# Second spectral stage on columns folded a second time: four 98-column products side by side in one PSUM bank

### What is the reference?

```python
x = moe(attention(q, k, v, beta))     # (B=4, S=768, DM=384)
X = np.fft.fft(x, axis=1)             # along the 768 positions
X = np.fft.fft(X, axis=2)             # along the 384 columns
u = x + np.real(X).astype(np.float32)
mu = np.mean(u, axis=-1, keepdims=True)
var = np.mean((u - mu) ** 2, axis=-1, keepdims=True)
un = (u - mu) / np.sqrt(var + 1e-06)
ch = np.maximum(un @ w_ch1, 0.0) @ w_ch2      # 384 -> 1536 -> 384
return u + ch
```

### Which lines change?

The 193 folded columns are folded a second time, about their own middle, into 97 even and 96 odd ones. Each of the four parts of A's result is then contracted with a table of only 98 columns (cosines and sines, even and odd output columns apart), and the four products land side by side in one bank, each on its own and not summed in PSUM. ScalarE copies the sine half of the bank to SBUF; VectorE forms the difference (the tile) and the sum (the mirror tile) with the even and odd columns interleaved, and adds both to x in a low and a high part. One product M gives a tile and its mirror together; position 384, which has no tile of its own, is a product of one row (M 0), placed into row 0 of the mirror tile by two copies. The GpSimd copies go. The second fold adds two instructions on 576 columns and two on one row. The column table shrinks from 4 x 388 to 4 x 98 columns and is staged in one piece, not two. The tensor `row_r` grows from 33 to 128 partitions.

```diff
@@ -117,12 +118,11 @@
     ang = 2 * np.pi * ((d * e) % DM) / DM
     cos, sin = np.cos(ang), np.sin(ang)
     sin[:, 0] = sin[:, ED - 1] = 0.0
-    tab_d = np.zeros((C, 4, 2 * EP), np.float64)
-    for n, rows in enumerate((range(0, 97), range(97, ED), range(1, 97), range(97, ED - 1))):
-        r = list(rows)
-        left, right = (cos[r], cos[r]) if n < 2 else (-sin[r], sin[r])
-        tab_d[:len(r), n, 0:ED] = left
-        tab_d[:len(r), n, EP:EP + ED] = right
+    tab_d = np.zeros((C, 4, QW), np.float64)
+    for n, (table, parity) in enumerate(((cos, 0), (cos, 1), (sin, 1), (sin, 0))):
+        lo, hi = D_PART[n][2:4]
+        part = table[lo:hi, parity::2]
+        tab_d[:hi - lo, n, 0:part.shape[1]] = part
     return {"c_dft_s": tab_s.astype(np.float32).reshape(C, -1).copy(),
             "c_dft_d": tab_d.astype(np.float32).reshape(C, -1).copy()}
 
@@ -130,10 +130,9 @@
 LAYERS = 2
 N_ITEMS = LAYERS * B
 N_CHUNKS = 2 * FT // 2
-A_PART = ((0, 97, EW), (97, ED, EW), (ED, ED + 96, HALF), (ED + 96, DM, HALF))
-K_ROWS = [hi - lo for lo, hi, _ in A_PART]
-M_PART = ((0, (0,)), (0, (3,)), (C, (1, 4)), (2 * C, (2, 5)))
-M_OF = {t: n for n, (_, tiles) in enumerate(M_PART) for t in tiles}
+D_PART = ((0, 0, 0, QE, EW), (0, 1, 0, QD, EW), (1, 0, 1, QE, HALF), (1, 1, 1, QD, HALF))
+K_ROWS = [hi - lo for _, _, lo, hi, _ in D_PART]
+M_AT = (0, 1, 3, 2)
 T_COLS = ST * 4 * RANK
 
 
@@ -421,6 +426,27 @@
     def x_tiles(n):
         at = n % B * DM
         return x_sb[:].rearrange("p (c n) -> p c n", c=ST)[:, :, at:at + DM]
+
+    def x_pair(n, m):
+
+        at = n % B * DM
+        return x_sb[:].rearrange("p (a c n) -> p a c n", a=2, c=HT)[:, :, m, at:at + DM]
+
+    def two_parts(ap):
+
+        return ap.rearrange("p t (b w) -> p t b w", b=3)[:, :, 0::2, 0:QE]
+
+    def row_parts(ap):
+
+        return ap[:].rearrange("p (b w) -> p b w", b=3)[:, 0::2, 0:QE]
+
+    def by_parity(bank, which):
+
+        return bank[:, 2 * QW * which:2 * QW * (which + 1)].rearrange("p (two i) -> p two i", two=2)
+
+    def in_order(ap):
+
+        return ap.rearrange("p (i two) -> p two i", two=2)
 
     def tile(n, half, t):
 
@@ -729,13 +754,6 @@
             for at in (0, 32):
                 nc.gpsimd.memset(tr_r[at:at + 1, 1:ES:2].bitcast(F32), -2.0).then_inc(m_zero, 1)
             pool.wait_ge(m_zero, 4)
-            for n in range(B, N_ITEMS):
-                pool.wait_ge(m_sfree, USE["A", n, 1] + 1)
-                for dst, src in ((a3_h, at_h), (a3_l, at_l)):
-                    for k in range(2):
-                        nc.gpsimd.tensor_copy(dst[0:K_ROWS[k], k, 1:C], src[0:K_ROWS[k], k, 1:C])
-                        last = nc.gpsimd.tensor_copy(dst[0:K_ROWS[k], k, 0:1], src[0:K_ROWS[k], k, ES - 1:ES])
-                last.then_inc(m_a3, 1)
 
         @block.vector
         def _(dve):
@@ -790,33 +808,65 @@
                                                 ALU.subtract if o else ALU.add).then_inc(m_fold, 1)
                     x384 = x_at(n, HT)[0:1]
                     nc.vector.tensor_copy(row[:, ED - 2:0:-1], x384[:, ED:DM]).then_inc(m_fold, 1)
+                    dve.wait_ge(m_fold, FOLDS * (n - B) + 4)
+                    quarters = fold.rearrange("p a t d -> p (a t) d")
+                    front, back = quarters[:, :, 0:QD], quarters[:, :, ED - 1:QD:-1]
+                    nc.vector.tensor_tensor(quarters[:, :, 2 * C:2 * C + QD], front, back, ALU.subtract).then_inc(m_fold, 1)
                     dve.wait_ge(m_fold, FOLDS * (n - B) + 5)
                     nc.vector.tensor_tensor(row[:, 1:ED - 1], x384[:, 1:ED - 1], row[:, 1:ED - 1],
                                             ALU.add).then_inc(m_fold, 1)
                     nc.vector.tensor_copy(row[:, 0:ED:ED - 1], x384[:, 0:ED:ED - 1]).then_inc(m_fold, 1)
+                    nc.vector.tensor_tensor(front, front, back, ALU.add).then_inc(m_fold, 1)
+                    dve.wait_ge(m_fold, FOLDS * (n - B) + 8)
+                    nc.vector.tensor_tensor(row[:, 2 * C:2 * C + QE], row[:, 0:QE], row[:, ED - 1:QD - 1:-1],
+                                            ALU.subtract).then_inc(m_fold, 1)
+                    front, back = row[:, 0:QD], row[:, ED - 1:QD:-1]
+                    dve.wait_ge(m_fold, FOLDS * (n - B) + 10)
+                    nc.vector.tensor_tensor(front, front, back, ALU.add).then_inc(m_fold, 1)
                 elif kind == "low":
                     dve.wait_ge(m_both, n - B + 1)
-                    nc.vector.tensor_tensor(both_l[:, :, 0:ED], fold[:, 0, :, 0:ED], both_h[:, :, 0:ED], ALU.subtract)
-                    nc.vector.tensor_tensor(both_l[:, :, ED:DM], fold[:, 1, :, 1:ED - 1], both_h[:, :, ED:DM], ALU.subtract)
-                    nc.vector.tensor_tensor(row_l[:, 0:ED], row[:, 0:ED], row_h[:, 0:ED], ALU.subtract).then_inc(m_low, 1)
+                    for o in range(2):
+                        nc.vector.tensor_tensor(both_l[:, :, o], two_parts(fold[:, o]), both_h[:, :, o], ALU.subtract)
+                    nc.vector.tensor_tensor(row_l, row_parts(row), row_h, ALU.subtract).then_inc(m_low, 1)
                 elif kind == "A":
                     i = item[2]
-                    rows, width = K_ROWS[i], A_PART[i][2]
+                    rows, width = K_ROWS[i], D_PART[i][4]
                     dve.wait_ge(m_shi, HI[item] + 1)
                     nc.vector.tensor_tensor(at_l[0:rows, i, 0:width], bank_of(item)[0:rows, 0:width],
                                             at_h[0:rows, i, 0:width], ALU.subtract).then_inc(m_sfree, 1)
                 elif kind == "M":
-                    dve.wait_ge(m_sfull, USE[item] + 1)
                     bank = bank_of(item)
-                    for t in M_PART[item[2]][1]:
-                        own, other = (0, EP) if t < HT else (EP, 0)
-                        xt = x_at(n, t)
-                        nc.vector.tensor_tensor(xt[:, 0:ED], xt[:, 0:ED], bank[:, own:own + ED], ALU.add)
-                        last = nc.vector.tensor_tensor(xt[:, ED:DM], xt[:, ED:DM],
-                                                       bank[:, other + ED - 2:other:-1], ALU.add)
-                    last.then_inc(m_sfree, 1)
+                    if item[2] == 0:
+                        dve.wait_ge(m_sfull, USE[item] + 1)
+                        nc.vector.tensor_copy(in_order(row_384), by_parity(bank[0:1], 0)).then_inc(m_sfree, 1)
+                        return
+                    m = item[2] - 1
+                    turn = HT * (n - B) + m
+                    dve.wait_ge(m_sines, turn + 1)
+                    sine = sines[:].rearrange("p (two i) -> p two i", two=2)
+                    nc.vector.tensor_tensor(in_order(mixed[:, 0]), by_parity(bank, 0), sine, ALU.subtract)
+                    nc.vector.tensor_tensor(in_order(mixed[:, 1]), by_parity(bank, 0), sine, ALU.add).then_inc(m_sfree, 1)
+                    dve.wait_ge(m_sfree, USE[item] + 1)
+                    low, high = mixed[:, :, 0:ED], mixed[:, ::-1, ED - 2:0:-1]
+                    both_x = x_pair(n, m)
+                    if m:
+                        nc.vector.tensor_tensor(both_x[:, :, 0:ED], both_x[:, :, 0:ED], low, ALU.add)
+                        nc.vector.tensor_tensor(both_x[:, :, ED:DM], both_x[:, :, ED:DM], high, ALU.add).then_inc(m_mixed, 1)
+                        return
+                    xt = both_x[:, 0]
+                    nc.vector.tensor_tensor(xt[:, 0:ED], xt[:, 0:ED], low[:, 0], ALU.add)
+                    nc.vector.tensor_tensor(xt[:, ED:DM], xt[:, ED:DM], high[:, 0], ALU.add).then_inc(m_own, 1)
+                    dve.wait_ge(m_sfree, USE["M", n, 0] + 1)
+                    dve.wait_ge(m_own, n - B + 1)
+                    for o in range(2):
+                        last = nc.vector.tensor_copy(mixed[0:1, o], row_384[:])
+                    last.then_inc(m_mirror, 1)
+                    dve.wait_ge(m_mirror, n - B + 1)
+                    xt = both_x[:, 1]
+                    nc.vector.tensor_tensor(xt[:, 0:ED], xt[:, 0:ED], low[:, 1], ALU.add)
+                    nc.vector.tensor_tensor(xt[:, ED:DM], xt[:, ED:DM], high[:, 1], ALU.add).then_inc(m_mixed, 1)
                 elif kind == "stat":
-                    dve.wait_ge(m_sfree, USE["M", n, M_OF[item[2]]] + 1)
+                    dve.wait_ge(m_mixed, HT * (n - B) + item[2] % HT + 1)
                     nc.vector.bn_stats(stats[:, item[2]], x_at(n, item[2])).then_inc(m_ln, 1)
                 elif kind == "root":
                     dve.wait_ge(m_ln, LNS * (n - B) + ST)
@@ -1123,14 +1173,20 @@
                     act.wait_ge(m_fold, FOLDS * (item[1] - B) + FOLDS)
                     if item[1] == B:
                         act.wait_ge(m_zero, 4)
-                    nc.scalar.copy(both_h[:, :, 0:ED], fold[:, 0, :, 0:ED])
-                    nc.scalar.copy(both_h[:, :, ED:DM], fold[:, 1, :, 1:ED - 1])
-                    nc.scalar.copy(row_h[:, 0:ED], row[:, 0:ED]).then_inc(m_both, 1)
+                    for o in range(2):
```

(69 more changed lines are left out.)

### Where does the old version spend its time?

The page is one execution under the profiler, slowest core; times in us unless marked ns, Lnnn a source line. Parts: engine busy times, 40 slices in busy tenths (PEclk is TensorE's granted clock), DMA queues, the critical chain, the costliest instruction groups (busy, mean ns, idle before and its releaser), DMA issues.

```text
span 1056.3 us, 25901 instructions
## 1 busy us (share of the span) xinstructions
PE 1014.6 (96%) x11250; PEld 957.1 (91%) x11250; DVE 538.8 (51%) x1075; ACT 396.2 (38%) x762; POOL 166.3 (16%) x216
## 2 busy tenths in 40 slices
PE   4899999999999999999999999999999999999998
PEld 3678888888887899999999999999999999999998
DVE  7788888877876734423222342663344243434222
ACT  4777777677776522211121121242112112211111
POOL 7354444443432200000000000000000000000000
PEclk9999999999999999999999999999999999999999
DMA  5222222212201220100000000220100000010001
GB/s 134 51 52 53 53 53 52 53 39 52 53 18 52 89 93 16 61 1 1 1 1 2 1 1 1 72 79 1 40 6 24 19 28 23 1 39 7 23 30 38
DMA packets 80879, 37.26 MB, mean 35 GB/s; under 512 B 53320, under 2 KB 79744, under 8 KB 80768
## 3 DMA queue, kind: packets, MB, share of 16 engines
q1 hardware_dynamic: 80768, 35.61, 12.5%
HBM read 30.89 MB, written 7.13 MB: 36 GB/s over the span
## 4 chain that ended last, share of the span: by engine, by line
PE 91%; ACT 5%; DVE 2%; issue 1%; DMA 0%; POOL 0%; DVEq 0%; SPq 0%; ACTq 0%
PE zb L1318 9%; PE zb L1320 9%; PE zb L1319 9%; PE xb L1318 6%; PE xb L1319 6%; PE xb L1320 6%; PE xb L1455 5%; PE pb L1575 5%; PE pb L1318 4%; PE pb L1320 4%; PE pb L1319 4%; PE zb L1435 3%; PE cb L1499 2%; ACT xi L1149 2%; PE cb L1515 2%; PE cb L1511 2%
## 5 line engine op out<-in xcount | busy, mean ns | idle before, releaser
L763 DVE SCALAR_TENSOR_TENSOR hid_l<-zb,hid_h 128x384 fp32r<-128x384 f32 x192 | 107.0, 558 | 365.0 <-ACT hid_h L1109 364.7
L1109 ACT ACTIVATE hid_h<-zb 128x384 fp32r<-128x384 f32 x192 | 94.4, 492 | 499.1 <-PE zb L1320 499.0
L1318 PE MATMUL zb<-act_h,w1h 128*128 128x384 f32 x576 | 193.1, 335 | 0.0
L1320 PE MATMUL zb<-act_h,w1l 128*128 128x384 f32 x576 | 192.7, 335 | 0.0
L1319 PE MATMUL zb<-act_l,w1h 128*128 128x384 f32 x576 | 192.4, 334 | 0.0
L1318 PE MATMUL xb<-w2h,hid_h 128*128 128x384 f32 x384 | 133.6, 348 | 0.5
L1319 PE MATMUL xb<-w2l,hid_h 128*128 128x384 f32 x384 | 128.7, 335 | 0.0
L1320 PE MATMUL xb<-w2h,hid_l 128*128 128x384 f32 x384 | 128.6, 335 | 0.0
L858 DVE CAST_PREDICATED zi<-merge_mask,zb 128x512 f16<-128x512 uint8 x144 | 99.7, 702 | 35.5 <-PE zb L1435 34.7
L1149 ACT CAST xi<-xb 128x512 f16<-128x512 f32 x144 | 85.9, 597 | 61.6 <-PE xb L1455 59.4
L1318 PEld LDWEIGHTS zb<-act_h,w1h 128*128 128x128 f32 x576 | 108.1, 188 | 0.5
(11 more groups left out here) (202 smaller groups left out, 1764.2 us busy)
## 6 DMA issues: line engine op xcount, KB each, us to landing
stage<-moe_w_ch SPq DMA_DIRECT2D x24, 384.0 KB, 3.1
kq_t<-q_t SPq DMA_DIRECT2D x24, 256.0 KB, 3.4
k_raw<-k SPq DMA_DIRECT2D x24, 192.0 KB, 3.0
v_in<-v SPq DMA_DIRECT2D x24, 192.0 KB, 2.6
y_mem<-x_sb SPq DMA_DIRECT2D x12, 192.0 KB, 6.6
out<-x_sb SPq DMA_DIRECT2D x12, 192.0 KB
out<-y_mem SPq DMA_DIRECT2D x8, 192.0 KB
stage<-c_dft_s SPq DMA_DIRECT2D x3, 385.0 KB, 3.0
```

The lines of the kernel that those rows point to most:

```text
L763: nc.vector.scalar_tensor_tensor(hid_l[:, f % 2], up_b[f % 2][:, 0:HALF], 0.0, hid_h[:, f % 2], ALU.max, ALU.subtract).then_inc(m_hl, 1)
L1109: nc.scalar.activation(hid_h[:, f % 2], up_b[f % 2][:, 0:HALF], ACT.Relu).then_inc(m_hh, 1)
L1318: nc.tensor.matmul(bank, ah, bh, start=start, stop=False)
L1320: return nc.tensor.matmul(bank, al, bh, start=False, stop=stop)
```

### How long did it take before?

| | |
|---|---|
| median of 3 runs | 1057.54 us (1056.85 to 1058.31) |
| profiled execution: time / span | 1058.11 / 1056.3 us |
| PE busy | 1014.6 us (96%), 11250 matmuls |
| PEld (weight loads) busy | 957.1 us (91%) |
| DVE busy | 538.8 us (51%) |
| ACT busy | 396.2 us (38%) |
| POOL busy | 166.3 us (16%) |
| granted TensorE clock, mean | 0.996 of full |
| chain of waits that ended last | PE 91%, ACT 5%, DVE 2%, issue 1% |

### What happened to the run time?

Change in run time: -1.8%.

| | before | after |
|---|---|---|
| median | 1057.79 us (1056.85 to 1058.31, 4 runs) | 1038.18 us (1037.93 to 1038.65, 4 runs) |
| ratio | | 0.9815, 95% interval 0.9803 to 0.9828 |
| profiled span | 1056.3 us | 1036.6 us |

A forecast was written before the change was run, and what follows sets the result against it. The prediction took TensorE to bound the kernel from about 640 us on. It summed 1057.5 - 17 (TensorE's saving) + 1.5 (stalls) = 1042 us, range 1035 to 1050.

The forecast's parts named there:

- The price of a short matmul: M on TensorE: each of 36 matmuls of 98 columns per item costs 0.11 us, needing a full 128-column weight load; 4.0 us.
- The ones with a single weight column: M on TensorE: the six added matmuls with a single row cost 0.3 us per item.
- The rival that load and stream add up: M's short matmuls: load and stream don't overlap, 0.155 us each, and the gain falls to about 11 us; no chance given.
- TensorE saves 17 us: M on TensorE: 8.5 us removed per item, 4.0 and 0.3 us added; 4.2 us saved per item, 17 over four.
- The term for VectorE: VectorE's heavier folds make hid_l late: a stall of a few tenths of a us per item, 1 to 2 us in all.
- The last fold piece: VectorE, second fold: the piece goes from some 2.5 to 4.7 us, in steps of about 3.1 us of TensorE's time.
- The reasoning on room: VectorE and ScalarE beside TensorE: TensorE's gain stays as long as they keep up; M's extra VectorE work falls in steps with room.
- The way to the other side: Heavier fold and ScalarE-to-VectorE chain hold back hid_l 5 us per item; time about 1061 us; slower given 0.05.
- if they take less than 0.11 us: M's short matmuls on TensorE: if each takes less than 0.11 us, the gain rises to 20 us; no chance given.
- GpSimd's copies give nothing: GpSimd: its copies were hidden, so dropping them gives nothing.

### Why was the prediction right, and where it was off?

The kernel became 19.6 us faster (1057.79 to 1038.18 us), and 15.5 us were forecast (1042 us, range 1035 to 1050). The main cause is the one forecast. TensorE's queue bounds the kernel from 640 us on, and the matmuls of the second transform (M) in it became cheaper: before, 192 of 388 columns, 0.177 us apart, took 33.9 us; after, 144 of 98 columns and 24 with a single weight column take 16.5 us.

The price of a short matmul: forecast as 0.11 us, that of its 128-column weight load, not of its 98 columns. The trace has 0.112 us. Two runs show the cause: with the stream doubled to 196 columns in three parts of four the time stayed (1038.44 us), and with the load halved to 64 columns (half of the positions left out) the distance fell to 0.058 us and the time to 1031.61 us. The ones with a single weight column take 0.049 us (0.05 forecast). The rival that load and stream add up (0.155 us) has fallen with the same runs.

The term "TensorE saves 17 us" measured 16.4 us: 17.5 us in the matmuls themselves, less 1.1 us because the first long matmul behind a row of short ones has its own load uncovered (0.24 us instead of 0.18). For the rows of twelve this is no cost beyond the sum: the first short one of a row takes 0.05 us where the sum had 0.11, and the two nearly cancel. What the sum lacked is the same 0.06 us behind each of the four rows of single-column ones, and the 0.002 us between 0.11 and 0.112.

The term for VectorE, 1.5 us of stalls because the folds hold back hid_l (the low part of the hidden activations, which TensorE's next product down needs), was wrong in size: no wait of TensorE for it is in the trace. The last fold piece takes 3.6 us, not 4.7. It took 2.15 us before, not 2.5, and grew by 1.5 us, not 2.2: in this trace most of VectorE's instructions start 0.07 to 0.1 us before the end of the one ahead, and those on a single row cost only 0.15 to 0.35 us. hid_l behind it is ready 0.88 us before TensorE wants it. The reasoning on room was right: one more instruction of 0.8 us there cost nothing (1038.03 us), three cost 6.7 us (1044.84 us), and five brought the kernel back to the time of before (1058.66 us), in part because TensorE's clock fell behind the longer stalls. The way to the other side that the prediction named, a fold piece that holds hid_l back, is thus real and about 0.9 us per item away.

The step that was missing is the 33 partitions. Eight products of the first transform, which bring in the one middle position, contract over the partitions of the row tensors, and the change lets these grow from 33 to 128; the sum gave this nothing. It is worth 2.9 us, by itself in the kernel before (1054.81 us beside 1057.69) and taken out of the changed kernel (1041.03 us). A matmul of 33 or 64 rows between full ones hides neither its own weight load nor its successor's; one of 65 rows does (1038.76 us, against 1041.63 with 64). It could have been read: the list of waits of the kernel before has 3.5 us in which weight loads at these products wait, in 16 places.

In sum: 1057.8 - 16.4 (M and the matmuls behind it) - 2.9 (row products) - 0.4 (attention stage, within its scatter between executions) = 1038.1 us. The 20 us that the prediction allowed for "if they take less than 0.11 us" came out for another reason: they take 0.112 us. That this branch met the number is luck; the mechanism of the main term is not. GpSimd's copies give nothing, as forecast (1038.39 us with them put back).

### What carries over to other kernels?

Where TensorE's queue is full, price a matmul by the longer of its stream and the weight load that has to run beside it, the next one's. Folding the moving side pays only until the load of the 128 weight columns (0.11 us here) is longer, and from there only fewer or narrower loads help: one load of twelve less gave 0.85 us (1037.33 us). Mixing short matmuls with long ones does not help (1039.48 us). Before giving VectorE more to do, measure from the trace how long before its use the next result on the critical path is ready: here 0.88 us decided, not the 53% of busy time. A matmul with 33 or 64 rows between full ones is worth padding with zeros to 65 or more; fewer than 33 were not measured.

### What was not expected of the hardware?

Rows: a matmul with 33 or 64 contraction rows cost about 0.34 us more than one with 65 or 128, between neighbours of 128 rows (0.86 against 0.52 us over three distances). The Trainium skill (TensorEngine Tiling (Array Packing), section "When to Use Tiling") has a contraction of 64 or fewer as a case for row tiling. The boundary in these runs is the same; the price between full-height neighbours is what they add. The Trainium skill (TensorE: Matmul & The Clock Gate, section "Part 3: Packing small matmuls — row/col tiling") says in one line that loads overlap running matmuls only when their row groups differ, and in its paragraph on the mechanism that a load into a background weight buffer is pulled ahead too. The traces here disagree with the first and fit the second: full-height loads hide completely behind full-height matmuls (0.173 us between starts for 384 columns, with a load each). It is the load whose rows fit into half of the array, and the full-height one behind it, that are not hidden. Why that is so, no run here shows.

Clock: with five extra VectorE instructions TensorE stalled four times for 3.0 us. With three of the stalls came 3.4 us at 1.2 GHz, which cost 1.6, 1.6 and 1.3 us; at the first the clock fell only 1.2 us after the matmuls had resumed. With the fourth stall, of the same length, it did not fall, nor with the four stalls of 1.4 us when three instructions were added.
